# Slot weights of the token mixing made batch by batch with a running maximum, two more places in the weight ring, and an earlier sum of a head's halves on VectorE

## The chip, the core and the metric

The kernel runs on one core of a Trainium2 chip. The metric is the time of one execution on the device, in microseconds (us). Engines are named as in the profile: PE (TensorE, matmuls), PEld (its weight loads), DVE (VectorE), ACT (ScalarE), POOL (GpSimd) and SP (SyncE, which here issues all DMAs). PSUM is the memory into which PE writes; it is used in four pairs of banks, mb, xb, yb and zb, each with two halves of 512 columns.

## The reference

Three layers follow each other: causal attention with a decay for 4 batches, 8 heads, 576 tokens and head width 64; a gated MLP (512 to 2048 to 512) over the 2304 tokens; and a soft mixture of experts with 32 slots, four for each of 8 experts.

```python
# attention, per batch and head
scores = scale * q @ k.T + (cum[:, None] - cum[None, :])   # causal
attn = exp(scores - max); attn = attn / (sum(attn) + 1e-9)
x = attn @ v                       # heads side by side: (2304, 512)
# MLP
h = x @ w_in; x = (h * (1.0 / (1.0 + np.exp(-1.702 * h)))) @ w_out
# soft mixture of experts
logits = x @ phi                                  # (2304, 32)
d = np.exp(logits - logits.max(0, keepdims=True)) # over all tokens, per slot
d /= d.sum(0, keepdims=True) + 1e-09
slot_input = d.T @ x                              # the dispatch: (32, 512)
slot_out[e] = np.maximum(slot_input[e] @ w1[e], 0) @ w2[e]   # 8 experts
c = softmax of logits over the slots, per token
out = c @ slot_out
```

The maximum and the sum of `d` run over all 2304 tokens, so the dispatch needs the tokens and logits of all four batches.

## The kernel before, in words

**Order.** Each engine runs a list of steps that `batch_steps` writes out; all lists have the same steps in an order of the engine's own. Attention works head by head. While batch b is in attention, PE does the MLP of batch b-1 in between: the MLP is cut into 64 "units" of 12 matmuls of 288 columns (`unit`, L1204), and `spread_units` lays them into nine gaps (`f()`) of each head. A unit counts 1, any other step in the list counts `POST_WORK` = 0.3. Units of kind 0 make a piece of the hidden layer (ScalarE's tanh L736 and VectorE's L925 empty the bank), units of kind 1 a piece of `x2t`, the transposed output (VectorE, L930 and L932). PE writes units into the two halves of mb in turn: `bank_order` lists all users of mb, and each waits until its predecessor but one has been emptied (`wait_bank`). Batch 3's MLP runs alone at the end (`last_units`).

**After a batch's MLP.** The logits of its 576 tokens are five tiles (four of 128 tokens, one of 64). Between the first units of the next batch PE makes the logits with the slots on the partitions (step "logits", L1142; the four tiles go to four groups of 32 columns of PE, the fifth to the first group again), turns the tokens' `x2t` back to token rows (steps "token" 0 to 4, L1125, copied to `x2tok` by ScalarE, L722), and turns the logits (step "turn", L1148 and L1149, copied to `l5` by VectorE). Within later units VectorE takes the maximum per slot over the batch's tokens (`keep_maxima`), stores the logits (`keep_values`) and makes the softmax over the slots for each token (`token_max` to `token_weights`). The steps of batch 2 use banks of their own (xb, yb, zb), as attention is over.

**The tail.** After unit 61 of the last batch comes step `("post", 0)`: logits and transposes of tiles 0 and 1. After unit 63 comes `("post", 1)`: logits of tiles 2, 3 and 4, transposes of 2 and 3, the turn, the maximum over batches and over partitions (L943 to L947, with a transpose and a product on PE), the exponentials of all 20 tiles (L950, L754), their sum, and the dispatch: 20 products of 128 tokens x 32 slots x 512 columns (L1232), each in two records. Then the sum becomes a reciprocal (L964, L966), the dispatch is scaled (L968), summed over its four column groups and transposed (L1243), and copied to `slot_t` (L973). `busy` products (L1159, 9 + 3 + 14) only fill PE's waits. Each expert is then an "up" (L1256), a ReLU, two transposes (L1282), a "down" (L1295) and a transpose of the result (L1274); the first four also carry the token weights' split and transposes (`split_c`, `turn_c`). At the end 20 products (L1312) make the output, which is copied by ScalarE and VectorE and written out.

**Expert weights.** There are 16 tiles of 2 MB (an "up" and a "down" for each expert) and a ring of 10 places: four in `ring_a`, in attention's memory, free once batch 3's attention is done; five in `ring_b`, in the MLP's memory; and `ring_x`, whose memory `x2tok` (15 tiles of tokens) holds until the dispatch is done. SP loads the four of `ring_a` in eight halves under the last batch's units (where a unit's j is 2), the five of `ring_b` from eight units before the end on, `ring_x` after the dispatch, and the six others as places come free. SP's queue also carries the MLP's weights (`stage`, L497).

**The sum of a head's halves.** A head's output comes as two halves in `pv_ps` (xb). ScalarE copies one to `olow` (L707) and VectorE adds the other (L850, step "pv"). PE's transposes of the next q and k (step "qk", L1037) write the same bank and wait for `o_sum`. On VectorE this step is `late`, and stands in the slot after the head's products.

Of the kernel before, what the change touches and what calls it, by code (L numbers as in the profile page):

```python
# [64 lines left out]
LAST_POST = ((0, 1), (2, 3, 4))  # L65
RING = 4
TURN_AT = 6
SOFTMAX_AT = (8, 9, 10, 11, 18, 19, 20, 21)
SOFTMAX_EXP = 13
BUSY = (9, 3, 14)  # L70
# [28 lines left out]
def mlp_steps(m, begin, end):  # L99

    steps = []
    for u in range(begin, end):
        steps.append((0, ("unit", u)))
        if m and u == 0:
            steps.append((-1, ("logits", 0)))
        elif m and u <= QT:
            steps.append((-1, ("token", u - 1)))
        elif m and u == TURN_AT:
            steps.append((-1, ("turn", 0)))
    return steps  # L110
# [13 lines left out]
def last_units():  # L124

    m = BATCH - 1
    return (held_steps(m) + mlp_steps(m, 0, U_MLP - 2) + [(0, ("post", 0))]
            + mlp_steps(m, U_MLP - 2, U_MLP) + [(0, ("post", 1))])


def bank_order():

    order = []
    for m in range(BATCH):
        for u in range(U_MLP):
# [7 lines left out]
            elif m and u == TURN_AT:  # L143
                order.append(("turn", m - 1, 0))
    return order


def batch_steps(engine, begin, heads, following, mlp, m):
# [13 lines left out]
    for slot in range(0 if begin else 1, HEADS + 1):  # L162
# [63 lines left out]
        else:  # L226
            steps += (f() + vsplit + pt(0) + f() + score(1) + pt(1) + late + f() + score(2) + pt(2)
# [5 lines left out]
def build(nc, q, k, v, f, w_in, w_out, phi, w1, w2, out):  # L233
    ctx = ExitStack()
    with ctx:
# [14 lines left out]
        ones = sb("ones", [P, P])  # L250
        phi_sb = sb("phi_sb", [P, KM, SLOTS])
        x2_mem = ExitStack()
        x2tok = sb("x2tok", [P, 3 * QT, MODEL], F32, x2_mem)
        x2_mem.close()

        ring_x = sb("ring_x", [P, 4096])
        ct4 = sb("ct4", [P, BATCH * QT, P], F32R)
        c4 = sb("c4", [P, QT, 4, SLOTS], F32R)
        sb("x2_rest", [P, 3 * QT * MODEL - 4096 - BATCH * QT * P - QT * 4 * SLOTS])
        logits = sb("logits", [P, BATCH * QT, SLOTS])  # L260
# [3 lines left out]
        gm = sb("gm", [P, BATCH, SLOTS])  # L264
# [52 lines left out]
        x2last = sb("x2last", [P, QT, MODEL], F32, tail_a)  # L317
        ring_a = [sb(f"ring_a{i}", [P, 4096], F32, tail_a)[:, :] for i in range(4)]
        ew = sb("ew", [P, BATCH * QT, SLOTS], F32, tail_a)
# [6 lines left out]
        gmax = sb("gmax", [P, SLOTS], F32, tail_b)  # L326
        smax = sb("smax", [SLOTS, 1], F32, tail_b)
        dmax = sb("dmax", [SLOTS, SLOTS], F32, tail_b)
        sel4 = sb("sel4", [P, SLOTS], F32, tail_b)
        bmax = sb("bmax", [P, SLOTS], F32, tail_b)  # L330
        es4 = sb("es4", [P, 4, SLOTS], F32, tail_b)
        den = sb("den", [P, 1], F32, tail_b)
        rden = sb("rden", [P, 1], F32, tail_b)
        part = sb("part", [P, MODEL], F32, tail_b)
        slot_t = sb("slot_t", [P, KM, SLOTS], F32, tail_b)
        ox = sb("ox", [P, P], F32, tail_b)
        so4 = sb("so4", [P, MODEL], F32R, tail_b)
        tail_b.close()
# [994 lines left out]
```

## Time and profile before

| | |
|---|---|
| median of the timed runs | 763.99 us (762.84, 764.31, 763.99) |
| the profiled execution | 763.06 us; its span, first to last instruction, 761.3 us |
| PE | 711.8 us busy, 94% of the span |
| DVE, ACT, POOL | 444.2, 436.6, 399.2 us busy (58%, 57%, 52%) |
| granted clock of TensorE | mean 0.989 of full speed |
| DMA | 96.65 MB, mean 127 GB/s; near 400 GB/s in most of the last 90 us |
| chain that ended last | PE 77%, DVE 9%, ACT 7%, DMA 3% |

The busy times are those of the profiled execution. A busy share tells of the whole span, and the stages have different limits, so the rows below are read by stage: the first 100 us are the attention of batch 0 alone, from about 100 to 580 attention and MLP are interleaved, from about 580 to 687 the last MLP runs alone, then come the tail and the experts. A wait that the profile puts down to an engine is inferred from the last event before it.

### The profile page before, as it was taken

To read this page: it belongs to the slowest core of one execution; us is meant where nothing else is said; L and a number is where in the kernel's file an instruction comes from. 1 tells how busy PE (TensorE), PEld (TensorE's weight loads), DVE (VectorE), ACT (ScalarE), POOL (GpSimd) and SP (SyncE) were. 2 spreads that over 40 slices of the span, in tenths; PEclk is the share of its full clock that TensorE was granted. 3 is DMA by queue.
4 is the path that set the end of the run, shared out by engine and by line. 5 is a ranking of instruction groups with operands and counts; after the bars stand their busy time and mean duration, and the time that the engine had idled before them with its cause. 6 is when DMAs were issued, how large, how long until landed. Compare 5 with 4: busy or idle time off the path is not lost.

```text
span 761.3 us, 15776 instructions
## 1 busy us (share of the span) xinstructions
PE 711.8 (94%) x6027; PEld 677.7 (89%) x6027; DVE 444.2 (58%) x1255; ACT 436.6 (57%) x1031; POOL 399.2 (52%) x439
## 2 busy tenths in 40 slices
PE   3899979999999999999999999999999999998983
PEld 3888879999999998999999989999999999995652
DVE  5898857676677656675666557766542332225413
ACT  4788866575757675666666675857563344331113
POOL 3355357474747755565757554757375576530000
PEclk9999989999999999999999999999999999999997
DMA  4433323332333333233421413332113545399986
GB/s 104 107 92 107 93 67 91 86 94 82 96 95 95 95 85 91 80 111 78 113 77 48 131 45 95 95 95 80 56 56 106 167 133 198 131 362 375 396 321 248
DMA packets 96506, 96.65 MB, mean 127 GB/s; under 512 B 61296, under 2 KB 61296, under 8 KB 96432
## 3 DMA queue, kind: packets, MB, share of 16 engines
q1 hardware_dynamic: 96432, 95.66, 41.0%
q8 instruction: 48, 0.79, 0.4%
q14 instruction: 26, 0.21, 0.1%
HBM read 90.84 MB, written 4.79 MB: 126 GB/s over the span
## 4 chain that ended last, share of the span: by engine, by line
PE 77%; DVE 9%; ACT 7%; DMA 3%; issue 2%; POOL 0%; SPq 0%; DVEq 0%; POOLq 0%
PE mb L1204 52%; PE yb L1057 6%; PE zb L1076 5%; PE xb L1103 5%; DMA ring_b<-in_moe_w 2%; PE xb L1037 2%; ACT prob L689 2%; DVE ptl L844 1%; DVE prob L838 1%; ACT xh L713 1%; PE mb L1256 1%; PE yb L1059 1%; DVE kl L806 1%; DVE qs L802 1%; PE yb L1295 1%
## 5 line engine op out<-in xcount | busy, mean ns | idle before, releaser
L1204 PE MATMUL mb<-xh,wih 128*128 128x288 f32 x512 | 159.0, 310 | 7.8 <-DVE xl L855 4.3
L1204 PE MATMUL mb<-gh,woh 128*128 128x288 f32 x512 | 156.5, 306 | 3.2 <-DVE x2t L932 3.2
L1204 PE MATMUL mb<-xl,wih 128*128 128x288 f32 x512 | 151.5, 296 | 0.0
L1204 PE MATMUL mb<-xh,wil 128*128 128x288 f32 x512 | 151.4, 296 | 0.0
L1204 PE MATMUL mb<-gl,woh 128*128 128x288 f32 x512 | 150.8, 294 | 0.0
L1204 PE MATMUL mb<-gh,wol 128*128 128x288 f32 x512 | 150.8, 294 | 0.0
L643 POOL TENSOR_TENSOR gl<-hid,gh 128x288 fp32r<-128x288 f32 x128 | 105.2, 827 | 74.6 <-ACT gh L730 72.9
L925 DVE SCALAR_TENSOR_TENSOR hid<-gate,mb 128x288 f32<-128x288 f32 x128 | 57.7, 451 | 116.2 <-ACT gate L736 115.1
L660 POOL TENSOR_TENSOR wol<-stage,woh 128x512 fp32r<-128x512 f32 x64 | 82.6, 1291 | 62.2 <-ACT woh L675 62.2
L689 ACT ACTIVATE prob<-prob,m_row 64x576 f32<-64x576 f32 (+4 forms) x160 | 96.5, 604 | 32.8 <-DVE m_row L824 31.9
L660 POOL TENSOR_TENSOR wil<-stage,wih 128x512 fp32r<-128x512 f32 x64 | 82.1, 1290 | 56.6 <-ACT wih L675 56.5
L1204 PEld LDWEIGHTS mb<-xh,wih 128*128 128x128 f32 x512 | 97.0, 189 | 11.3 <-DVE hid L925 5.9
L1204 PEld LDWEIGHTS mb<-gh,woh 128*128 128x128 f32 x512 | 96.3, 188 | 4.0 <-DVE x2t L932 3.9
L736 ACT ACTIVATE gate<-mb 128x288 f32<-128x288 f32 x128 | 52.5, 410 | 81.8 <-PE mb L1204 81.4
L1204 PEld LDWEIGHTS mb<-xl,wih 128*128 128x128 f32 x512 | 97.1, 190 | 0.0
L1204 PEld LDWEIGHTS mb<-xh,wil 128*128 128x128 f32 x512 | 96.7, 189 | 0.0
L1204 PEld LDWEIGHTS mb<-gl,woh 128*128 128x128 f32 x512 | 96.3, 188 | 0.0
L1204 PEld LDWEIGHTS mb<-gh,wol 128*128 128x128 f32 x512 | 96.0, 188 | 0.0
L702 ACT CAST pth<-zb 128x512 fp32r<-128x512 f32 (+1 forms) x128 | 62.7, 490 | 48.2 <-PE zb L1076 47.2
L824 DVE CUSTOM_DVE_ANT_0 prob<-yb,cum_b 64x576 f32<-64x576 f32 (+4 forms) x160 | 83.6, 537 | 11.2 <-issue 10.4
L932 DVE SCALAR_TENSOR_TENSOR x2t<-mb,x2t 128x288 f32<-128x288 f32 x96 | 43.4, 455 | 71.0 <-PE mb L1204 70.9
L844 DVE TENSOR_TENSOR ptl<-zb,pth 128x512 fp32r<-128x512 f32 (+1 forms) x128 | 73.1, 571 | 17.9 <-ACT pth L702 17.1
(196 smaller groups left out, 1462.0 us busy)
## 6 DMA issues: line engine op xcount, KB each, us to landing
stage<-in_moe_w_in SPq DMA_DIRECT2D x64, 256.0 KB, 3.0
stage<-in_moe_w_out SPq DMA_DIRECT2D x64, 256.0 KB, 2.6
ring_a<-in_moe_w SPq DMA_DIRECT2D x16, 1024.0 KB, 7.9
ring_b<-in_moe_w SPq DMA_DIRECT2D x14, 1024.0 KB, 13.0
cum_b<-cum_dram SPq DMA_DIRECT2D x32, 288.0 KB, 3.6
qk_in<-in_q SPq DMA_DIRECT2D x32, 144.0 KB, 3.0
qk_in<-in_k SPq DMA_DIRECT2D x32, 144.0 KB, 3.4
v_in<-in_v SPq DMA_DIRECT2D x32, 128.0 KB, 3.2
```

The source lines that it names most:

```text
L643: pool.tensor_tensor(gl[:, i % FT, HALF * (i // FT):HALF * (i // FT + 1)], hid[:, i % RING, :], gh[:, i % FT, HALF * (i // FT):HALF * (i / ...
L660: pool.tensor_tensor(lo[:, t, :], stage[:, t % 2, :], hi[:, t, :].bitcast(F32), ALU.subtract).then_inc(w_lo, 1)
L689: nc.scalar.activation(prob[0:r, par, POFF[i]:POFF[i] + w], prob[0:r, par, POFF[i]:POFF[i] + w], ACT.Exp, bias=m_row[0:r, par, i:i + 1], s ...
L702: nc.scalar.copy(pth[:, lo:hi], zb[:, c % 2, 0:hi - lo]).then_inc(p_hi, 1)
L736: nc.scalar.activation(gate[:, j % RING, :], bank_of("unit", m, u)[:, 0:HALF], ACT.Tanh, scale=GATE / 2).then_inc(h_tanh, 1)
L824: nc.vector.tensor_tensor_reduce(prob[0:r, par, o:o + w], ybf[0:r, base:base + w], cum_b[0:r, par, 0:w], 1.0, 3e38, ALU.add, ALU.min, m_ro ...
L844: nc.vector.tensor_tensor(ptl[:, lo:hi], zb[:, c % 2, 0:hi - lo], pth[:, lo:hi].bitcast(F32), ALU.subtract).then_inc(p_lo, 1)
L925: nc.vector.scalar_tensor_tensor(out=hid[:, j % RING, :], in0=gate[:, j % RING, :], scalar=1.0, in1=bank[:, 0:HALF], op0=ALU.add, op1=ALU. ...
L932: nc.vector.scalar_tensor_tensor(out=dst, in0=bank[:, 0:HALF], scalar=0.5, in1=dst, op0=ALU.mult, op1=ALU.add).then_inc(unit_out, 1)
L1057: mm(ybf[:, base + k0:base + k0 + kw], qs[:, par, P * i:P * i + P], x[:, par, k0:k0 + kw], start=not last, stop=last, skip_group_check=True)
L1076: ins = tr(zb[:, c % 2, at:at + P], prob[:, par, POFF[i] + P * kt:POFF[i] + P * kt + P], swapped if back else ident)
L1204: ins = mm(bank[:, 0:HALF], a[:, t, P * (j % 4):P * (j % 4) + P], x[:, t, cols], start=(i == 0), stop=(i == 11))
```

## The change

- **Batch by batch.** For each batch the kernel takes the maximum per slot over its logits (`slot_max`), keeps the running one in `low_max` (as a negative), makes the exponentials against it with the slots on the partitions (`exponentials`, ScalarE, at unit 3), turns them (step "turn_e", after unit 7), and multiplies them with that batch's tokens (step "send", after unit 9: five products instead of 20 at the end). VectorE adds this to `acc`, scaled by `kept`, the exponential of the change of the maximum (`keep_sent`), and does the same to the sum (`keep_sum`). `x2tok` holds five tiles instead of fifteen, and every batch reuses them.
- **The tail.** The last batch's steps are three: `("post", 0)` as before, but with a wait for a fill of the unused pad in the logits' bank; `("post", 1)` before the last unit, with the first two of four transposes of tiles 2, 3 and 4 (`AHEAD`); `("post", 2)` after it. The maximum is taken straight from the logits' bank. The groups' maxima are made one over partitions by a transpose, a minimum over a row and a product (`top_row`, `row`, `top_back`), and end in `factor`, which goes with the reciprocal of the sum into `sel_f`, the operand that sums the groups. The last batch's logits are turned after the dispatch, and its token weights are made beside the first expert. The fillers are 2 + 3 + 3.
- **Ring.** Eleven places: `ring_x` first, then five in `ring_a`, then five in `ring_b`. Tile 0 is loaded in two halves while batch 1's MLP runs, tiles 1 to 5 in ten halves under the last units (every sixth unit), 6 to 10 from eight units before the end on.
- **The sum of the halves.** `late` stands directly after the first transpose group in VectorE's list, ahead of the next gap.

```diff
...
-SOFTMAX_AT = (8, 9, 10, 11, 18, 19, 20, 21)
+TURN_E_AT = 7
+SEND_AT = 9
+MAX_AT = 2
+EXP_AT = 3
+FIRST_EXPERT_AT = (18, 34)
+SEL_AT = 40
+SOFTMAX_AT = (10, 11, 18, 19, 20, 21)
-BUSY = (9, 3, 14)
+BUSY = (2, 3, 3)
...
-            + mlp_steps(m, U_MLP - 2, U_MLP) + [(0, ("post", 1))])
+    return (held_steps(m) + mlp_steps(m, 0, U_MLP - 2) + [(0, ("post", 0))] + mlp_steps(m, U_MLP - 2, U_MLP - 1)
+            + [(0, ("post", 1))] + mlp_steps(m, U_MLP - 1, U_MLP) + [(0, ("post", 2))])
...
-            steps += (f() + vsplit + pt(0) + f() + score(1) + pt(1) + late + f() + score(2) + pt(2)
+            steps += (f() + vsplit + pt(0) + (late if engine == "dve" else []) + f() + score(1) + pt(1) + f() + score(2) + pt(2)
...
# SP
-                    if last and j == 2:
+                    if isinstance(m, int) and m == 1 and u in FIRST_EXPERT_AT:
+                        load_half_expert(0, FIRST_EXPERT_AT.index(u))
+                    if last and u % 6 == 2 and u // 6 < 2 * len(ring_a):
 
                         sp.wait_ge(x_lo, 4 * BATCH)
-                        load_half_expert(u // 16, u % 16 // 8)
+                        load_half_expert(1 + u // 12, u // 6 % 2)
...
-            sp.wait_ge(t_pe, 3)
-            load_expert(NR - 1)
...
# ScalarE
+            def exponentials(m, x):
+                act.wait_ge(max_made, m + 2)
+                wait_from(act, e_turned, m)
+                nc.scalar.activation(et[:, :], x[:, 0:P + 64], ACT.Exp, bias=low_max[:, m + 1:m + 2],
+                                     accum_out=bsum[:, m:m + 1]).then_inc(e_made, 1)
+                nc.scalar.activation(kept[:, m:m + 1], low_max[:, m:m + 1], ACT.Exp, scale=-1.0,
+                                     bias=low_max[:, m + 1:m + 2]).then_inc(kept_made, 1)
...
+            act.wait_ge(top_spread, 1)
+            act.wait_ge(top_made, 1)
+            nc.scalar.activation(factor[:, :], top_back[:, 0:1], ACT.Exp, bias=top[:, 0:1]).then_inc(factor_made, 1)
+            nc.scalar.copy(x2tok[:, 3, P * AHEAD:MODEL], last_tokens[3][:, P * AHEAD:MODEL]).then_inc(token_out, 1)
...
# VectorE
+                elif st == ("post", 0):
+
+                    dve.wait_ge(acc_made, 1 + m)
+                    dve.wait_ge(lt_made, 1 + m)
+                    nc.vector.memset(last_logits[32:64, P:P + 64], -3e38)
+                    nc.vector.memset(last_logits[64:P, P:P + 64], -3e38).then_inc(lt_made, 1)
...
+            def slot_max(m, x):
+                nc.vector.tensor_reduce(bmax[:, m:m + 1], x[:, 0:P + 64], AX_X, ALU.max).then_inc(max_raw, 1)
...
+            def keep_sent(m, bank):
...
+                nc.vector.scalar_tensor_tensor(out=acc[:, :], in0=acc[:, :], scalar=kept[:, m:m + 1], in1=bank,
+                                               op0=ALU.mult, op1=ALU.add).then_inc(acc_made, 1)
...
# PE
+                elif st == ("post", 0):
+                    pe.wait_ge(unit_out, m * U_MLP + U_MLP + 2 - 4)
+                    pe.wait_ge(lt_made, 1 + m + 1)
...
+                    for i in LAST_POST[1]:
+                        turn_last(i, 0, AHEAD).then_inc(post_token, 1)
+                elif st == ("post", 2):
+                    pe.wait_ge(unit_out, m * U_MLP + U_MLP + 2 - 1)
+                    slot_logits(last_logits, LAST_POST[1], 0, KM - 1)
+                    pe.wait_ge(unit_out, m * U_MLP + U_MLP + 2)
+                    slot_logits(last_logits, LAST_POST[1], KM - 1, KM).then_inc(post_logits, 1)
...
+            def send(bank):
+                for i in range(QT):
+                    g, r = i % 4, QW[i]
+                    ins = mm(bank[32 * g:32 * g + SLOTS, :], ewt[0:r, i, :], x2tok[0:r, i, :],
+                             start=(i < 4), stop=(i in (1, 2, 3, 4)), skip_group_check=True)
+                return ins
...
+            tr(top_row[0:1, 0:P], low_max[:, m + 1:m + 2], ident[:, :]).then_inc(top_turned, 1)
+            busy(BUSY[0], last_sent)
+            pe.wait_ge(e_made, m + 1)
+            turn_slots(last_turn, et).then_inc(e_turned, 1)
+            pe.wait_ge(row_made, 2)
+            mm(top_back[:, 0:1], row[:, :, :].rearrange("o g s -> o (g s)"), ident[0:1, 0:1], start=True, stop=True
+               ).then_inc(top_spread, 1)
+            busy(BUSY[1], last_sent)
+            pe.wait_ge(ewt_made, m + 1)
+            pe.wait_ge(token_out, QT * (m + 1))
+            send(last_sent).then_inc(sent, 1)
...
+            pe.wait_ge(sel_scaled, 1)
+            pe.wait_ge(acc_made, 2 + m)
             for t in range(KM):
-                ins = mm(xb[:, 1, SLOTS * t:SLOTS * t + SLOTS], part[:, P * t:P * t + P], sel4[:, :],
+                ins = mm(slot_ps[:, SLOTS * t:SLOTS * t + SLOTS], acc[:, P * t:P * t + P], sel_f[:, :],
...
```

## Rows read from the trace of the kernel before

**Rows 1.** By stage: busy PE, PEld, DVE, ACT, POOL (records), clock, DMA share, GB/s

```profile
420.00:600.00 180.00, 177.66 (x1423) 174.57 (x1422) 99.71 (x281) 109.22 (x260) 109.01 (x115) 1.00 0.30 85
600.00:680.00 80.00, 80.00 (x606) 80.00 (x605) 24.69 (x56) 30.39 (x71) 47.52 (x47) 1.00 0.59 195
680.00:702.00 22.00, 19.17 (x182) 14.55 (x184) 10.19 (x30) 3.80 (x7) 0.00 (x0) 1.00 1.01 383
```

**Rows 2.** Timeline, heads with units: start, us, what [idle before, releaser]

```profile
202.80 0.74 DVE L850 TENSOR_TENSOR xst<-xb,olow 64x576 f32<-64x576 f32 x1
...
203.64 0.69 PE L1037 MATMUL xb<-ident,qk_in 96*128 96x96 f32 x6 [1.03 <-issue]
...
288.61 0.33 PE L1148 MATMUL mb<-ident,lt 128*128 128x128 f32 x1 [0.78 <-ACT x2tok L722]
```

**Rows 3.** Chain that ended last, hand-over: start, us, what, records

```profile
681.65 1.00 PE yb L1142 x16
...
686.91 0.47 DVE x2t L932
...
687.42 1.07 PE yb L1142 x16
688.49 1.02 PE xb L1154 x8
...
691.23 0.30 PE zb L1217
...
691.55 0.29 DVE smax L945
...
694.40 4.50 PE xb L1232 x40
698.90 0.33 PE zb L1238 x2
...
699.25 0.17 DVE den L964
...
699.64 0.76 DVE part L968
...
700.45 1.09 PE xb L1243 x8
...
701.91 1.96 PE mb L1256 x32
```

**Rows 4.** Experts: SP's and PE's timeline, last row from the chain

```profile
672.16 16.73 SPq L504 DMA_DIRECT2D ring_b<-in_moe_w  x10
...
730.97 2.34 PE L1295 MATMUL yb<-ring_a,x2last 128*4 128x128 f32 x64
...
734.87 1.91 PE L1256 MATMUL mb<-ring_b,slot_t 128*4 128x256 f32 x32 [1.20 <-DMA ring_b<-in_moe_w]
...
736.97 1.93 PE L1295 MATMUL yb<-ring_a,x2last 128*4 128x128 f32 x64
...
739.89 1.37 PE L1295 MATMUL yb<-ring_b,x2last 128*4 128x128 f32 x42 [0.28 <-DMA ring_b<-in_moe_w]
...
723.78 16.07 DMA ring_b<-in_moe_w
```

**Rows 5.** Timeline of PE at the old turn, last batch

```profile
593.84 0.27 PE L1148 MATMUL zb<-ident,lt 128*128 128x128 f32 x1
...
594.19 0.29 PE L1204 MATMUL mb<-xl,wih 128*128 128x288 f32 x1
```

**Rows 6.** ACT's groups, 680 to 704: count, busy us, mean ns, idle before

```profile
L761 ACT ACTIVATE x2last<-mb 128x256 f32<-128x256 f32 x1 | 0.4, 383 | 7.0 <-PE mb L1256 7.0
L756 ACT ACTIVATE e<-e 128x160 f32<-128x160 f32 x1 | 0.3, 336 | 2.2 <-DVE e L895 2.2
```

**Rows 7.** Busy by stage where PE stood still at the first change-over

```profile
98.00:100.00 2.00, 0.00 (x0) 0.00 (x0) 0.94 (x2) 1.16 (x3) 2.00 (x3) 0.84 0.35 76
...
104.00:106.00 2.00, 2.00 (x10) 1.98 (x10) 0.86 (x2) 1.15 (x3) 0.31 (x1) 0.50 0.00 0
```

More of the change, by code:

```diff
@@ L109, in mlp_steps @@
             steps.append((-1, ("turn", 0)))
+        elif m and u == TURN_E_AT:
+            steps.append((-1, ("turn_e", 0)))
+        elif m and u == SEND_AT:
+            steps.append((-1, ("send", 0)))
     return steps
@@ L144, in bank_order @@
                 order.append(("turn", m - 1, 0))
+            elif m and u == TURN_E_AT:
+                order.append(("turn_e", m - 1, 0))
+            elif m and u == SEND_AT:
+                order.append(("send", m - 1, 0))
     return order
@@ L461, in bank_of @@
             if m == BATCH - 2 and kind != "unit":
-                return last_tokens[i] if kind == "token" else yb[:, 0, :] if kind == "logits" else zb[:, 0, :]
+                if kind == "token":
+                    return last_tokens[i]
+                return {"logits": yb[:, 0, :], "turn": zb[:, 0, :], "turn_e": zb[:, 1, :], "send": xb[:, 0, :]}[kind]
             return mb[:, place[kind, m, i] % 2, :]
@@ L745, in step @@
                         w_split(m * 32 + 8 * pieces[0] + pieces[1] + t, pieces[1] // 4, t)
+                    if m and u == EXP_AT:
+                        exponentials(m - 1, lt)
                     if m and u == SOFTMAX_EXP:
@@ L933, in unit @@
                                                        op0=ALU.mult, op1=ALU.add).then_inc(unit_out, 1)
+                if m and u == MAX_AT:
+                    dve.wait_ge(lt_made, 1 + m)
+                    slot_max(m - 1, lt)
+                if m and u == SEND_AT + 3:
+                    keep_sum(m - 1)
+                if last and u == SEL_AT:
+                    for i in range(4):
+                        at = ident[32 * i:32 * i + 32, 32 * i:32 * i + 32]
+                        nc.vector.tensor_copy(sel4[32 * i:32 * i + 32, :], at)
+                        ins = nc.vector.tensor_copy(blk4[32 * i:32 * i + 32, :, :],
+                                                    at.unsqueeze(1).broadcast_to([32, 4, SLOTS]))
+                    ins.then_inc(sel_made, 1)
@@ L1222, in _ @@
-            busy(BUSY[2])
-            pe.wait_ge(t_act, 1)
-            pe.wait_ge(t_dve, 4)
-            pe.wait_ge(token_out, 1 + BATCH * QT)
-            nt = BATCH * QT
-            def dispatch(t):
-                x = x2tok[:, t, :] if t < 3 * QT else x2last[:, t - 3 * QT, :]
-                g = t % 4
-                return mm(xb[32 * g:32 * g + 32, 0, :], ew[:, t, :], x, start=(t < 4), stop=(t >= nt - 4))
-            for t in range(nt):
-                ins = dispatch(t)
-            ins.then_inc(t_pe, 1)
```

342 lines of the change are left out of this document (206 added, 136 removed).

## The prediction

> **What bounds the kernel now.** I read the table by stage first [rows 1]: its second number is TensorE's busy time. With heads and units together TensorE (PE) is the bound: 177.7 of 180 us from 420 to 600, then 80.0 of 80. VectorE (DVE) and ScalarE (ACT) have a third or more of each stretch free, so work added to PE there adds to the time almost one for one, and work added to the others costs nothing until PE waits for it. Next I read the waits that PE does show in that stretch [rows 2]: one of 1.03 us before the transposes of q and k at 203.64, and one of 0.78 us for ScalarE's token copies at 288.61 (the same step of the next batch shows it again: two of them). The first is put down to "issue", but VectorE's sum of a head's halves (L850) runs from 202.80 to 203.54 and PE goes on 0.1 us later, so that sum is its releaser. Then the chain of waits from 680 on [rows 3]: the last unit ends at 686.89 and the first expert starts at 701.91. These 15.0 us are a hand-over between engines, with the dispatch (20 products, 40 records, 4.50 us) as its largest piece. Last come the experts [rows 4]. The chain runs into the DMA that lands at 739.85, and that looks as if the weights set the end; but the PE rows around it show how little is lost: 1.20 us before the last "up", 0.28 before the last "down", and 0.41 within the "down" at 730.97 (2.34 us, where the one at 736.97 takes 1.93). So the weights hold the end back by 1.9 us in all, and no more can be won from them.
>
> **Part 1: work moved under the units (a cost).** Of the 20 dispatch products 15 leave the tail for the units of the second, third and last batch. A batch has five token tiles and four column groups: the rows of the old dispatch are 10 rounds of four records in 4.43 us (694.40 to about 698.83), 0.44 a round [rows 3]. Five tiles take two rounds for the first four and two more for the fifth alone: 4 x 0.44 = 1.76 us, and about 0.1 to change back to the units' shape, so 1.85. Three batches: +5.55 us. The new transposes of the exponentials cost what the old turn does. A unit's products start 0.13 us apart (606 records in 80 us [rows 1]), so without the turn at 593.84 the second product of the next unit would start at 593.97, and it starts at 594.19 [rows 5]: 0.22 each, +0.66. ScalarE gets two exponentials, a sum and two small copies a batch (0.34 us for 160 columns [rows 6], by my estimate some 1.2 in all), VectorE a maximum, a scaled sum of 512 columns (like L968's 0.76 [rows 3]) and small ones, less the two steps over l5 that go. Both have the room. But ScalarE is already late at the token copies [rows 2], and 0.75 us is put ahead of them: I take 0.2 us in each of two batches, between 0 (its idle time takes it up) and 0.75. I also worked out where the 0.3 per extra step moves the units. The steps up to the turn keep their order on PE. The turn of the exponentials comes after a head's last products, which gives VectorE more than 2 us to empty the bank before. The dispatch comes between the first two transpose groups of the next head, and there VectorE waits for it ahead of its ptl step: its scaled sum, the ptl step and the moved sum, some 0.75 each (L968, L850), stand against five transposes (0.64 at 1.02 for eight) and a unit (12 products, 1.58) on PE, plus the 0.4 until ScalarE has that unit's gate: just enough. I take nothing for it; a stall is a rival below. In the third stretch the banks are separate and nothing else runs.
>
> **Part 2: the sum of the halves sooner (a gain).** In a slot whose third gap holds no unit, PE goes straight from the scores to the q and k transposes, which wait for this sum. That is the 1.03 us at 203.64. The sum is now two steps sooner, its inputs are there (ScalarE copies them before the first pth), and VectorE's next unit finds it idle or ahead: -1.03. By my placing, the second batch's units now have such an empty gap too (fourth slot), which the change covers. Part 1 and 2: +5.55 +0.66 +0.4 -1.03 = +5.6 us. Bounds: +4.2 (ScalarE's share nothing, a round of 0.40, a second such wait gone) to +9.
>
> **Part 3: the tail.** On the clock of the trace before:
> - The first step after the units now waits for two fills of the pad in PSUM, which VectorE does only after it has emptied the preceding unit: 0.47 (as at 686.91), some 0.3 for two small instructions, hops of 0.04. PE started this step at 681.65 with no wait [rows 3]: +0.85.
> - Six of the transposes come ahead of the last unit: 6/8 of 1.02 = +0.77. The last unit ends at 688.5 instead of 686.89.
> - Nine of the twelve logit products no longer wait for it, and three do: VectorE's copy to 689.05, then 0.55, 689.6 (the whole step took 1.07 and its reader started at once: no more than 1.1).
> - Maximum of 192 columns straight from PSUM 0.4 (L945: 0.29 for 128), one-column minimum 0.17 (as L964) and hops: 690.2. Transpose to VectorE 0.32 (691.23 to 691.55). VectorE holds a 256-column copy (0.4, as ScalarE's 0.38 [rows 6]) ahead of the row's minimum, so that is 690.85 to 691.15, its spread 0.25, the one-column product 0.35: 691.75. ScalarE's factor 0.2, and its copy of 256 columns 0.38: 692.4. The path over the exponentials (0.55, turn 0.4, two copies 0.5) is there at 691.8, not last.
> - Dispatch of five tiles 1.8: 694.2. Product for the denominator 0.4 as at L1238, three small VectorE instructions 0.6: 695.2. Scaled sum 0.78, eight products 1.09 + 0.04, slot_t and start 0.37 (701.54 to 701.91): 697.5.
> So 4.4 us sooner than 701.91. Bounds: 2.9 (each of some twenty hops 0.07 more) to 5.4 (VectorE's copy and the row path overlap).
>
> **Part 4: two more places.** One megabyte-pair of weights is loaded in the second batch, the others every six units instead of eight. Each issue lies on SP's queue behind a weight stage whose successor waits for a split anyway, and DMA is busy 0.30 to 0.59 of that time [rows 1]; I take 0, at most 1 us. Ten tiles instead of twelve remain after 672.16. At 12 tiles in 67.7 us [rows 4] the last lands near 672.2 + 10 x 5.64 = 728.6, and the last "down" wants it at 738.0 - 4.4 = 733.6. So the 1.9 us go, and nothing more: -1.9. The pace of the experts is then PE's and VectorE's own, and the output behind them is as before. The token weights that VectorE now makes after the first expert's copy (four small instructions, some 1 us) lie beside 1.9 us of "down".
>
> **Sum.** +5.6 - 4.4 - 1.9 = -0.7 us. The profiled execution took 763.06 (span 761.3), the three timed runs 762.84, 763.99 and 764.31; the four average 763.55. I forecast 763.55 - 0.7 = **762.9**. The case's own range is 761.3 to 764.6 from the bounds of parts 1 and 3, which seldom fall on one side together.
>
> **The rivals.**
> - *The middle is cheaper, the hand-over shorter.* If the turn's wait of 0.78, twice, goes with the gap that the turn now has to itself, and part 3 comes out at its better bound: 763.55 + 6.6 - 1.6 - 1.0 - 5.4 - 1.9 = 760.3. For it: that wait is at one of the steps that get another gap, and the two short chains of part 3 lie on different engines. Against: PE's order up to the turn is unchanged.
> - *The banks (slower).* The new steps take places in the alternation of mb's two halves, and a unit cannot start until VectorE has read the dispatch or ScalarE the turn. VectorE must add the dispatch before its ptl step. If it comes late, each visit costs PE an evacuation, 0.4 of gate and 0.47 of VectorE: four visits in the two batches with heads, +3.5: 766.4. It decides from 0.6 us a visit on. For it: the 0.78 at an old extra step [rows 2]. Against: my placing leaves most a unit's time.
> - *The clock.* The change drops 26 filler products in the tail to 8. The granted clock was 1.0 (2.4 GHz) from 680 to 702 with PE 19.2 of 22 us busy; where PE stood still at 98 to 100 it began to fall, to 0.84 in that row, and still ran at 0.5 (1.2 GHz) from 104 to 106 [rows 7]. In the new chain PE is busy about 6.9 of 9 us with no hole over 1 us. If it falls anyway, some 6 us of PE work at half speed cost +3: 765.9. The Trainium skill (TensorE: Matmul & The Clock Gate, Part 1) says that activity releases the gate and idleness closes it, which speaks against taking fillers out; by that rule the time is this rival's 765.9, by the row of 680 to 702 it is the forecast's.
> - *The places bring nothing* (the early load delays a weight stage by what the late ones save, or the waits at 734.87 and 739.89 stay): 764.8.
>
> **How the numbers follow.** Forecast 0.42, cheaper middle 0.25, banks 0.15, clock 0.09, places 0.09. The range of 8 in 10 takes in both sides: 760.2 to 766.6. A measurement of this kernel tells about 0.2%, 1.5 us, from no change: faster is below 762.5. The forecast's case gives 0.16 of that, the cheaper middle 0.22: faster 0.38. Slower (over 765.5) are most of banks and clock, 0.18. The rest, 0.44, is the same.
>
> **What the profile after would show.** Ten dispatch records a batch, the next unit about 1.85 us after the first. No wait over 0.2 us before q and k transposes. 9.0 us from the end of the last unit to the first expert (15.0 before); the clock at 1.0 there. No wait for ring tiles. Wrong would be: PE idle rows over 0.5 us at the units after the new steps, or a clock under 1.0 in the experts.

## The result: slower by 0.9%

The changed kernel took 771.37 us (median of four executions, 769.46 to 771.86), the kernel before 764.12 (four, 762.84 to 764.31): a ratio of 1.0094, with a 95% interval of 1.0073 to 1.0114. That is slower by some 7.2 us, outside the range of 760.2 to 766.6 and on the other side of no change than the forecast. The profiled executions took 771.26 (span 769.4) and 763.06 (span 761.3), so 8.1 us more of span have to be found.

The profile after, by stage. Columns are those of [rows 1]:

```profile
602.00:682.00 80.00, 78.65 (x586) 76.45 (x585) 28.65 (x64) 31.91 (x75) 48.76 (x48) 1.00 0.55 181
682.00:702.00 20.00, 18.92 (x168) 17.56 (x166) 6.07 (x19) 4.10 (x12) 2.23 (x3) 1.00 1.00 371
708.00:752.00 44.00, 39.85 (x817) 24.83 (x818) 14.66 (x50) 6.12 (x18) 0.00 (x0) 0.97 0.74 275
```

Under the last batch's units PE was busy for all 80 us before [rows 1]; now it stands still for 1.35 of them. The chain that ended last, in the hand-over, answers to [rows 3]:

```profile
699.03 1.04 PE yb L1274 x16
700.09 0.37 DVE bmax L970
...
701.30 0.33 PE mb L1280
...
702.20 0.26 ACT factor L831
702.46 0.27 ACT x2tok L832
...
702.87 2.04 PE mb L1286 x10
704.90 0.33 PE zb L1372 x2
...
705.86 0.75 DVE acc L978
...
706.75 1.08 PE xb L1380 x8
707.85 0.30 DVE slot_t L1077
...
708.19 3.36 PE mb L1393 x32
```

The last unit ends at 699.03 and the first expert starts at 708.19: 9.16 us, where it was 15.0. But the first expert's products take 3.36 us instead of 1.96, at a granted clock of 0.50 (1.2 GHz; columns as above):

```profile
708.00:710.00 2.00, 1.81 (x20) 0.70 (x24) 1.07 (x5) 0.34 (x1) 0.00 (x0) 0.50 1.04 423
```

PE repeats most of its schedule from one execution to the next within some 0.02 us. So the starts of the same unit in two traces can be subtracted, and a step in the difference points at an edit. Some places differ without any edit: the start (up to 0.9 us), the first unit of the third batch (0 to 0.5 us), the clock, the output and, as seen below, the place of the selector copies. Units are counted from 0, as in the code. After against before:

| stretch | after minus before, us |
|---|---|
| start, up to the third unit | +0.5 |
| first batch with heads (the sum of the halves) | -0.8 |
| second batch | +3.2 |
| third batch | +3.2 |
| last batch: two turns and the send | +2.8 |
| last batch, unit 43 | +1.6 |
| hand-over, with the step after unit 61 | -4.2 |
| experts to the mix (43.64 us instead of 43.01) | +0.6 |
| mix and output (17.57 us instead of 16.38) | +1.2 |

They add up to 8.1. The five rows between the start and the hand-over are the work moved under the units: +10.0, where parts 1 and 2 forecast +5.6 and at most +9. Only the hand-over did what was forecast; the runs take the other rows apart.

### The profile page after: what moved, and what is told of

The parts are those of the page before. It is cut to its first block, busy times and chain, and to the rows that moved or that the text cites. A ratio compares the mean times of both kernels' runs of the same rounds, so it can differ in the third digit from the quotient of the medians.

```text
span 769.4 us, 15826 instructions
## 1 busy us (share of the span) xinstructions
PE 719.2 (93%) x6017; PEld 677.7 (88%) x6017; DVE 447.8 (58%) x1266; ACT 439.2 (57%) x1053; POOL 399.3 (52%) x439
## 4 chain that ended last, share of the span: by engine, by line
PE 76%; DVE 11%; ACT 8%; issue 2%; DMA 0%; POOL 0%; SPq 0%; DVEq 0%; ACTq 0%; POOLq 0%
PE mb L1349 49%; PE yb L1166 6%; PE zb L1185 5%; PE xb L1212 5%; PE mb L1393 2%; DVE prob L920 2%; ACT prob L738 2%; PE xb L1146 2%; DVE ptl L926 1%; PE yb L1432 1%; ACT xh L762 1%; DVE kl L888 1%; DVE qs L884 1%; PE yb L1168 1%; PE mb L1286 1%
```

## Experiments

Each ratio is against the kernel before as it ran beside that kernel. Its median lay between 764.1 and 765.2 us, so a difference of less than 1 us between medians of different groups of runs says little.

### The sum of the halves, alone and taken back

The first adds this one edit to the kernel before; the second takes it out of the changed kernel.

```
-            steps += (f() + vsplit + pt(0) + f() + score(1) + pt(1) + late + f() + ...
+            steps += (f() + vsplit + pt(0) + (late if engine == "dve" else []) + f() + score(1) + pt(1) + f() + ...
```

> The kernel before with one part alone: VectorE's sum of the halves stands directly after the first transpose group. By the prediction the wait of 1.03 us before the q and k transposes at 203.64 goes and nothing takes its place: 0.6 to 1.0 us less than the kernel before (763.1 to 763.5 if that is 764.1). The rival says that the sum, put ahead of a unit's evacuation, holds the bank back: then a new PE wait of about 0.4 us stands before a unit (as one at 213.16 of the changed kernel does) and the net is 0 to -0.7 us.

> The changed kernel with the sum of the halves back in its old place. By the hand placing, two more batches then have a slot with an empty third gap (fourth slot), so PE waits about 1.0 us before the q and k transposes three times instead of once: 2 to 3 us more than the changed kernel. If the change's order is what costs, it is faster than the changed kernel.

Alone: 763.98 us against 764.58, ratio 0.9994 (0.9980 to 1.0009). By the medians this can't be told from no change. In the profile of the first batch the difference of the starts falls by 1.2 us at unit 39, where the wait of 1.03 [rows 2] is gone, and 0.35 comes back at unit 43; in the middle batches nothing changes. The returned part is a wait that the changed kernel has too:

```profile
213.16 0.40 PE L1349 MATMUL mb<-gh,woh 128*128 128x288 f32 x1 [0.38 <-DVE x2t L1030]
```

The likely reason, not tested by itself, is that VectorE now does the sum where it used to empty a unit. Taken back: 773.97 us, ratio 1.0120 (1.0089 to 1.0151), 2.6 us above the changed kernel. In that kernel PE stands still ahead of the q and k transposes of the two middle batches; in the changed kernel it doesn't (PE's groups, 240 to 590 us; first the one with the sum back, then the changed kernel):

```profile
L1146 PE MATMUL xb<-ident,qk_in 96*128 96x96 f32 x90 | 10.0, 246 | 2.7 <-issue 2.7
```

```profile
L1146 PE MATMUL xb<-ident,qk_in 96*128 96x96 f32 x90 | 9.9, 246 | 0.0
```

So the edit is worth 0.8 us on its own, and some 2.0 us more (1.0 in each middle batch, net of what comes back, and without the 0.5 at the third batch's first unit) in the changed kernel, whose added steps shift a unit out of these gaps.

### The second transposes at full width

```
-                return tr(bank[0:64, P:P + SLOTS], x[0:SLOTS, P:P + 64], ident[0:SLOTS, 0:SLOTS])
+                return tr(bank[0:64, P:2 * P], x[:, P:P + 64], ident[:, :])
```

> The changed kernel, but the second product of each turn works on the whole array (128 rows, 128 columns), as in the kernel before, instead of 32 rows and 32 columns. First theory, a change of the array's shape costs: a turn delays the next unit by 0.22 us instead of 0.44 to 0.48, so 0.2 to 0.25 less for each of six turns under the units, 1.3 us in all and some 0.3 more in the tail: 1.3 to 1.7 us less. Rival, the extra delay is only the wider distance of two separate transposes: no difference.

770.03 us, ratio 1.0075 (1.0050 to 1.0099), 1.3 under the changed kernel. The changed kernel's turn of the exponentials in the last batch (PE's timeline), and the same with the wide transpose:

```profile
601.75 0.30 PE L1349 MATMUL mb<-xh,wil 128*128 128x288 f32 x1
601.88 0.27 PE L1280 MATMUL zb<-ident,et 128*128 128x128 f32 x1
602.09 0.21 PE L1281 MATMUL zb<-ident,et 32*64 32x32 f32 x1
602.23 0.40 PE L1349 MATMUL mb<-gh,woh 128*128 128x288 f32 x1
602.47 0.29 PE L1349 MATMUL mb<-gl,woh 128*128 128x288 f32 x1
```

```profile
602.42 0.27 PE L1280 MATMUL zb<-ident,et 128*128 128x128 f32 x1
602.53 0.27 PE L1281 MATMUL zb<-ident,et 128*64 128x128 f32 x1
```

A step from full shape to full shape takes 0.11 to 0.13 us. Into the 32-row, 32-column transpose it takes 0.21, out of it 0.14 and then 0.24 to the unit's second product. The turn costs 0.46 us, the wide one 0.22 to 0.24, and the units show 0.21 to 0.23 less at each of four turns (two in the last batch, one in each middle one, where the other lies beside a wait anyway). The forecast had taken 0.22 from the old turn [rows 5]. That turn has a second transpose too, in a row that the forecast didn't show, but over the whole array:

```profile
593.95 0.27 PE L1149 MATMUL zb<-ident,lt 128*64 128x128 f32 x1
```

The change made it a transpose of 32 rows and columns, in the old turn and in the new one.

### What a send costs

Two kernels change its fifth token tile, which has 64 rows and runs alone on the first column group. The first spreads its 512 columns over the four groups and gives it 128 rows, the lower 64 of them zeros; its weights are relative to the first group's maximum, so this kernel adds them at the wrong scale for the others, and serves for its time alone. The second only gives it the 128 rows.

```
+                for g in range(4):
+                    ins = mm(bank[32 * g:32 * g + SLOTS, P * g:P * g + P], ewt[:, 4, :],
+                             x2tok[:, 4, P * g:P * g + P], start=False, stop=True, ...)
```

```
-                    ins = mm(bank[32 * g:32 * g + SLOTS, :], ewt[0:r, i, :], x2tok[0:r, i, :],
+                    ins = mm(bank[32 * g:32 * g + SLOTS, :], ewt[:, i, :], x2tok[:, i, :],
```

> The changed kernel with the fifth token tile of the weighting spread over the four column groups, 128 columns of it on each, with 128 rows (the lower 64 of them zeros), instead of all 512 columns on one group with 64 rows. First theory (a send costs 2.17 us rather than the 1.85 that the sum took because its fifth tile runs alone, on one group, and in another shape of the array): the products of a send last 1.4 us instead of 2.04, each of the three sends under units costs 0.6 to 0.8 us less, the one of the hand-over as much, in all 2.4 to 3.0 us under the changed kernel, 768.4 to 769.0. Second theory (the products are bound by their weight loads and their columns alike, and loads of x2tok for four more products cost what the shape gave): each send costs 2.0 us or more, and the time is within 0.6 of 771.3.

> The changed kernel with the fifth token tile of each weighting taken over 128 rows, the lower 64 of them zeros, on the same column group as in the changed kernel. This keeps the second round of 512 columns and takes only the change of the array's shape away. First theory (the second round is the cost: spreading it took 0.75 us off each send): 0 to 0.2 us less for each send, in all 0 to 0.8 us, time 770.6 to 771.4 in the units of the first session. Second theory (the change from 128 rows to 64 and back is the cost, as it was for the transposes at 0.22 us each): 0.4 to 0.75 us less for each send, in all 1.6 to 3.0 us.

Spread: 766.80 us, ratio 1.0035 (1.0019 to 1.0052). The send in the last batch, in the changed kernel and with the fifth tile spread:

```profile
605.36 0.30 PE L1349 MATMUL mb<-gh,wol 128*128 128x288 f32 x1
605.59 2.04 PE L1286 MATMUL xb<-x2tok,ewt 128*32 128x512 f32 x10
607.56 0.40 PE L1349 MATMUL mb<-gh,woh 128*128 128x288 f32 x1
607.79 0.29 PE L1349 MATMUL mb<-gl,woh 128*128 128x288 f32 x1
```

```profile
603.64 1.06 PE L1287 MATMUL xb<-x2tok,ewt 128*32 128x512 f32 x8
604.52 0.40 PE L1290 MATMUL xb<-x2tok,ewt 128*32 128x128 f32 x8
604.85 0.40 PE L1353 MATMUL mb<-gh,woh 128*128 128x288 f32 x1
```

From the last product before the send to the second one after it: 2.43 us, less the two steps of 0.13 that are there anyway, is 2.17. The forecast had 1.85. The spread took 0.75 or 0.76 us off each of the three sends under units; the rest of the difference of the medians, 4.6 us, lies by its profile in the hand-over (0.8 us), in the experts (0.9; the clock did not fall at the first one here), in the output (0.7) and in the start. With 128 rows alone (769.94 us, ratio 1.0064, 1.0044 to 1.0083) the units show 0.12 to 0.14 us less a send. So of the 0.75 us that the spread gives a sixth is the change of rows, and the rest is the second round on one group. That kernel's median fell by 1.4 us, more than these; in its profile the step at unit 43 (next) was smaller by 1.0 us.

### The selector copies

VectorE makes eight small copies for the end (four of 32 x 32, four of 32 x 128) after unit 40 of the last batch. The prediction had no line for them. This kernel spreads them over units 58 to 61.

```
-                if last and u == SEL_AT:            # SEL_AT = 40
-                    for i in range(4):
+                if last and SEL_AT <= u < SEL_AT + 4:   # SEL_AT = 58
+                    i = u - SEL_AT
```

> The changed kernel with the eight small copies of the identity (sel4, blk4) spread over units 58 to 61, where GpSimd has nothing left to do, instead of all at unit 40. Theory: three of the copies took 1.1 to 1.2 us each because GpSimd was at a weight split, and PE then waited 1.35 us for a bank; that wait goes, the copies take 0.2 each: 1.3 to 1.5 us less than the changed kernel. Rival: the eight copies are too many for one unit whoever else runs, and four units of two copies show the same long ones.

769.09 us, ratio 1.0060 (1.0039 to 1.0080); the step of 1.6 us at unit 43 is gone. VectorE's timeline in the changed kernel, what GpSimd does meanwhile, and PE:

```profile
657.53 0.47 DVE L1040 COPY sel<-ident 32x32 f32<-32x32 f32 x1
...
658.15 1.18 DVE L1040 COPY sel<-ident 32x32 f32<-32x32 f32 x1
...
659.47 1.17 DVE L1040 COPY sel<-ident 32x32 f32<-32x32 f32 x1
...
660.78 0.18 DVE L1040 COPY sel<-ident 32x32 f32<-32x32 f32 x1
```

```profile
657.92 2.68 POOL L709 TENSOR_TENSOR wil<-stage,wih 128x512 fp32r<-128x512 f32 x2
```

```profile
661.63 0.40 PE L1349 MATMUL mb<-gh,woh 128*128 128x288 f32 x1 [1.35 <-DVE x2t L1030]
```

The same copy takes 0.18 us when GpSimd is idle and 1.17 while GpSimd subtracts 512 columns; the two slow copies end at 659.33 and 660.64, which fits the middle and the end of GpSimd's two instructions (657.92 to 660.60). The first, at 657.53, took 0.47. (The expectation spoke of three slow copies; two are.) Only the 32 x 32 copies are hit: the 32 x 128 ones between them take 0.21 or 0.22, two of them with GpSimd at work. In the kernel with the late copies, all four 32 x 32 ones take 0.16 to 0.18. The Trainium skill (SBUF — State Buffer, SBUF: two separate sides) describes one port pair that VectorE's two-port operations and GpSimd's instructions lock against each other for a whole instruction; the two copies of 1.17 and 1.18 beside 0.18 agree with it. PE waits because VectorE then empties two units late. The step is not constant: 1.6 us in five traces with the copies at this place, 1.8 in one and 0.6 in one. The late kernel also gives each unit two copies instead of eight, so how much of the step the crowding alone would bring was not separated.

### Where the output lies in memory

In the changed kernel the output tiles begin at byte 147104 of each partition of SBUF (160 beyond a multiple of 256), in the kernel before at 160768 (a multiple). One kernel pads the changed one by 96 bytes, the other the kernel before by 160.

```
+        sb("pad", [P, 24])        # the kernel before: [P, 40]
         mlp_mem = ExitStack()
```

> The changed kernel with 96 bytes of padding ahead of the region that holds the weight stages, the rings and the output tiles. Nothing else differs. In the changed kernel the output tiles (ring_a) begin at byte 147104 of each SBUF partition, which is 160 beyond a multiple of 256; in the kernel before they begin at 160768, a multiple of 256; with the padding they begin at 147200, a multiple again. First theory (the output stage is longer because the stores' SBUF side is unaligned): the 20 stores take 11.98 to 12.20 us on their queue instead of 13.27, the mean packet 79 ns instead of 84, and the time from the first product of the mix to the end 16.4 us instead of 17.6; time 0.8 to 1.2 us under the changed kernel, about 770.3. Second theory (the output stage is longer by what the earlier stages left, or by chance): the stores stay at 12.7 to 13.3 us and the time at 771.3 within 0.5.

> The mirror of the last: the kernel before with 160 bytes of padding ahead of the same region, so that its output tiles begin 160 bytes beyond a multiple of 256. First theory (alignment): its 20 stores take 12.7 to 13.3 us instead of 11.98, the stage from the mix to the end 17.2 to 17.6 us instead of 16.4, and the time is 0.8 to 1.2 us above the kernel before, about 765.1 and a ratio of 1.001 to 1.0016. Second theory: no change, a ratio of 1.000 within 0.001.

The 20 stores on SP's queue (start, us): before, after, after padded, before shifted:

```profile
746.36 11.98 SPq L589 DMA_DIRECT2D result<-ring_a  x20
```

```profile
753.12 13.27 SPq L638 DMA_DIRECT2D result<-ring_a  x20
```

```profile
752.94 12.20 SPq L639 DMA_DIRECT2D result<-ring_a  x20
```

```profile
750.45 12.85 SPq L590 DMA_DIRECT2D result<-ring_a  x20
```

All 14 traces divide the same way: 11.98 to 12.20 us in the six that start on a multiple of 256, 12.70 to 13.27 in the eight that don't. From the first product of the mix to the end they take 15.9 to 16.4 us against 16.9 to 17.6. TensorE's clock is no rival here: the kernel with the wide turns and the padded one both ran the mix at full clock, and took 12.70 and 12.20. The padded kernel took 769.76 us, ratio 1.0060 (1.0040 to 1.0081), 1.6 us under the changed one. The shifted kernel before took 767.93 us against 765.16, ratio 1.0033 (1.0019 to 1.0047): more than was expected, 2.8 us. By its profile the excess is in the waits for the weights of the experts, whose places move with the output's. PE's waits for them in the kernel before were 1.20 and 0.28 [rows 4]; shifted:

```profile
737.61 1.91 PE L1257 MATMUL mb<-ring_b,slot_t 128*4 128x256 f32 x32 [1.65 <-DMA ring_b<-in_moe_w]
...
744.28 1.93 PE L1296 MATMUL yb<-ring_b,x2last 128*4 128x128 f32 x64 [1.93 <-DMA ring_b<-in_moe_w]
```

That is 2.1 us more, beside 0.5 of output. For the weights this rests on one profile: their last eight halves land 2.79 us apart in it and 2.59 in the kernel before, but in the changed kernel's traces these steps are 2.63 to 2.91 off the boundary and 2.53 to 2.67 on it, which overlap.

The move brings a third thing that the prediction had put down to DMA. Within the "down" of the sixth expert PE stands still for a moment, in the changed kernel at 740.68:

```profile
738.65 1.49 PE L1432 MATMUL yb<-ring_x,hxt 128*4 128x128 f32 x46
740.68 0.82 PE L1432 MATMUL yb<-ring_x,hxt 128*4 128x128 f32 x18 [0.55 <-issue]
...
746.81 1.93 PE L1432 MATMUL yb<-ring_a,hxt 128*4 128x128 f32 x64 [0.26 <-DVE hxt L1106]
```

Its own weights had landed 19 us earlier. This "down" lasts 1.93 to 2.34 us in the six traces on a multiple of 256 and 2.52 to 3.22 in the eight off it, again without overlap, while the others nearly always take 1.93. What PE waits for there stays open. On the stores, the Trainium skill (DMA: Bandwidth & Descriptors, How a descriptor splits into AXI transactions) says that the first transaction of a descriptor that doesn't start on a 256-byte boundary starts at the boundary below, and that the unused bytes cost beats; the traces agree in direction, with 12.87 us in the mean against 12.16, 6% more.

### Fillers against the clock

```
-BUSY = (2, 3, 3)
+BUSY = (2, 3, 10)
             ins.then_inc(slots_summed, 1)
+            busy(4, top_back)
```

> The changed kernel with filler products on TensorE in the two idle stretches of the hand-over, ahead of the products that sum the slots (0.74 us idle) and ahead of the first expert (0.38 us idle): ten and four instead of three and none. First theory (the granted clock falls at the first experts in some executions because TensorE had idled in the hand-over): no fall in the profile, the first expert's products take 1.9 us instead of 3.36, and the median is 0.7 to 1.5 us under the changed kernel. Second theory (the fall comes by chance, whatever the hand-over holds; the kernel before and four of the kernels run so far show none, with the same gaps): the median is within 0.5 us of the changed kernel's, 771.4, with a spread of 2 us between executions as before.

771.03 us, ratio 1.0085 (1.0068 to 1.0102): no change. The clock fell all the same (columns as above, the clock is the third number from the end):

```profile
706.00:708.00 2.00, 2.00 (x16) 1.75 (x15) 1.27 (x4) 0.00 (x0) 0.00 (x0) 1.00 1.01 387
708.00:710.00 2.00, 2.00 (x20) 1.58 (x24) 0.91 (x5) 0.00 (x0) 0.00 (x0) 0.85 1.03 420
710.00:712.00 2.00, 2.00 (x25) 0.69 (x20) 0.32 (x1) 0.34 (x1) 0.00 (x0) 0.50 1.04 420
```

TensorE was busy 2.00 of 2.00 us in the row before the fall, in it and after it, and ran at 0.5 (1.2 GHz). The first expert took 3.56 us. From 702.6 to the fall PE had one idle gap of 0.22 us. So filling the gaps doesn't keep this fall off. The fall was seen in six of the fourteen profiles, one of them the kernel before with the sum sooner, whose hand-over is the old one with all its fillers; it was not seen in the kernel with the late selector copies, whose hand-over is the changed one. What sets it off stays open.

### The terms together

The first kernel combines the padding, the wide transposes, the late selector copies, the fifth tile spread (at the wrong scale, as above), the fillers, and the two pad fills of the last logits' bank issued at unit 56. The second is the same with the fifth tile on one group and 128 rows, at its own scale. The third spreads the fifth tile in the three sends under units, with the maxima and sums that this needs.

```
+                if last and u == 56:
+                    nc.vector.memset(last_logits[32:64, P:P + 64], -3e38)
+                    nc.vector.memset(last_logits[64:P, P:P + 64], -3e38).then_inc(lt_made, 1)
```

> The changed kernel with everything that the runs pointed to: the padding of 96 bytes, the second transposes at full width (-1.3 us measured), the selector copies over four later units (-1.5), the fifth tile spread over four groups (-2.4 to -3.0), the two pad fills of the last logits bank issued at unit 56 instead of after unit 61 (-0.9), and more filler products in the hand-over, which hold TensorE's granted clock at 1.0 there (0 to -1.4). First theory (the whole loss against the forecast consists of these terms): 771.4 - 1.3 - 1.5 - 2.7 - 0.9 - 1.0 - 0.7 = 763.3 us, between 761.8 and 764.5, the kernel before's 764.1 or a little under it. Second theory (some of the terms hide each other, the next wait of the hand-over taking their place): 765 to 767 us.

> The combined kernel with the fifth tile left on one column group (128 rows, lower 64 zeros) instead of spread. First theory (the terms add, and the spread was worth 0.75 us on each of four sends): 761.3 + 3.0 = 764.3 us, between 763.5 and 765.0, the time of the kernel before. Second theory (zero rows give back most of what the spread gave): 761.5 to 763.0 us.

> The combined kernel with the fifth tile spread over the four groups in the three sends under units alone, in a form that computes the reference: each group takes the fifth tile's logits (VectorE copies them to the other three groups, three small copies more a batch), so each group's maximum covers them, ScalarE takes the exponentials in four activations instead of one (three more a batch), and the fifth tile's sum is added once, by one small VectorE operation more. The send of the hand-over stays on one group. First theory (the added small work on VectorE and ScalarE lies under units): 761.3 + 0.75 for the last send = 762.0 us, between 761.3 and 763.0, 0.2 to 0.5% under the kernel before. Second theory (the copies and activations hold up a hidden tile and with it TensorE, as the selector copies did): 0.5 to 1.0 us more for each batch, 763.5 to 765.0.

The first took 761.28 us against 765.16, ratio 0.9948 (0.9928 to 0.9969), under its range even (761.8 to 764.5); in its trace the wait of 0.96 us after unit 61 is gone, the step at unit 43 too, and the last unit's end and the first expert lie 8.5 us apart. So the terms add: the medians of the five kernels with one term each lie 1.3, 2.3, 4.6, 1.6 and 0.3 us under the changed kernel, 10.1 in all, and this one 10.1 with the pad fills in it. The second took 763.83 against 764.41, ratio 0.9989 (0.9977 to 1.0001): 7.5 us under the changed kernel, and level with the kernel before. The third took 766.03, ratio 1.0019 (1.0009 to 1.0029), above even its second theory's 763.5 to 765.0, whose mechanism the trace bears out. Each send is 0.62 us cheaper, but each middle batch pays 0.36, 0.38 and 0.23 us at units 2, 5 and 6 and 0.31 at unit 15. The payment at unit 2 comes before the exponentials: it is VectorE's copies of the logits that PE waits for.

```profile
270.45 0.90 DVE L977 COPY lt<-mb 32x64 f32<-32x64 f32 x4
...
271.71 0.55 PE L1268 MATMUL mb<-ident,x2t 128*128 128x128 f32 x3 [0.20 <-DVE lt L978]
```

For the later ones the likely source is ScalarE, with its four activations and their read-outs:

```profile
277.98 0.40 ACT L826 ACTIVATE et<-lt,low_max 128x128 f32<-128x128 f32 x1
278.29 0.19 ACT L826 ACTIVATION_READ_ACCUMULATOR et<-lt,low_max 128x1 f32 x1
278.38 0.33 ACT L828 ACTIVATE et<-lt,low_max 32x64 f32<-32x64 f32 x1
278.62 0.18 ACT L828 ACTIVATION_READ_ACCUMULATOR et<-lt,low_max 32x1 f32 x1
278.81 0.35 ACT L830 ACTIVATE et<-lt,low_max 32x64 f32<-32x64 f32 x1
279.17 0.34 ACT L832 ACTIVATE et<-lt,low_max 64x64 f32<-64x64 f32 x1
```

The last three and a read-out, 1.2 us (278.38 to 279.51), stand ahead of ScalarE's other work for units and heads, and ScalarE, half idle by its share of the span, seems not to have them to give at that place. No run takes the two engines' extra work apart.

## Why the prediction was wrong, by its steps

The step that failed is part 1, the price of the work moved under the units: with part 2, which covers the same stretch, +5.6 was forecast with a bound of +9, and the runs showed +10.0. Beside it failed the sentence that put the output at no change (+1.2), and the wins at the experts (-1.9 forecast, -0.8 behind the first expert and +1.4 at it).

- **Part 1, the sends** (3 x 1.85). The mechanism was right, the size was not: 2.17 each. Its four rounds cost about what the old dispatch's did (0.43 to 0.45 each), but the changes of the array's shape, into it, to the fifth tile's 64 rows and out of it, cost 0.3 more than the 0.1 taken.
- **Part 1, the turns** (3 x 0.22). Priced at the old turn [rows 5], whose two transposes both use the whole array, though the change makes the second one 32 rows and columns. Measured 0.41 to 0.46 for each new turn, and 0.23 more for the old one in the last batch: some +0.9 over the term.
- **Part 1, ScalarE and what is around the steps** (0.4). Measured is 3.2 us for each middle batch, of which a send and a turn explain 2.6: so 0.6 a batch instead of 0.2. It lies in small shifts behind the send, of which 0.12 is a wait of PE, before unit 14; the rest wasn't taken apart. With these three, +6.6 should have been +9.2.
- **Part 1, the step that wasn't there.** The selector copies move 0.2 us instructions to VectorE under units, and nobody priced them. They cost 1.6 us in the profiled execution. The kernel before had the warning in its trace: a VectorE product over 160 columns took 1.09 us at 618.90, with GpSimd in a subtraction of 512 columns from 618.50 to 619.81.
- **Part 2** (-1.03). Right in place and sign, 0.8 in size. The forecast that it also covers a new gap in the second batch held, for the third too, and was worth more than the term: without the edit the middle batches wait 2.7 us more at these transposes, net 2.0.
- **Part 3** (-4.4). Right: -4.2, with 9.16 us for 9.0, a wait of 0.96 for 0.85 after unit 61, and a send of 2.04 for 1.8. The bank rival didn't come: behind the sends no unit waits longer than 0.13 us.
- **Part 4** (-1.9). Both waits for DMA are gone, but only the 1.20 before the last "up" was won. In place of the 0.28 before the last "down" stands a wait of 0.26 for VectorE's copy, in every trace of a changed kernel. The 0.41 within a "down" was no wait for weights, and grew: that "down" took 2.85 us instead of 2.34, which goes with the addresses as shown above. So the experts were 0.8 us faster behind the first one. The weights' last landing, forecast at 728.6, came at 742.47, since the loads start and go on with the units and experts; it was still 4.3 us ahead of its use.
- **The clock.** It was a rival at 0.09 with +3 us, and came in the profiled execution with +1.4, but fillers don't keep it off, so the rival's reason isn't borne out.
- **The other rivals.** The turn's wait of 0.78 stands at 288.34 in the changed kernel as it stood before [rows 2], so the cheaper middle fell. The two more places left no wait for weights, though they won 0.8 and not 1.9.
- **"The output behind them is as before."** The miss with the simplest cause. The instructions are the same, but the allocation that makes room for the new tiles moved the output by 160 bytes off its boundary: +1.2 in the profiled execution, 1.6 between the medians with and without padding, and up to 2.8 when it is done to the kernel before, where the weights' waits are exposed.

Against the sum of -0.7: sends +1.0, turns +0.9, around them +0.8, selector copies +1.6, the sum of the halves +0.2, hand-over +0.2, the experts +2.5 (clock 1.4, and 1.1 less won from the waits), output +1.2, start +0.5. That is +8.9, and -0.7 + 8.9 = 8.2 beside the 8.1 of the profiled executions. The clock and the start, 1.9 of it, vary between executions of the same code and aren't shown to be the change's doing. Most of the rest is a cost that one doesn't see in the rows of the kernel before until one asks what shape, what neighbour and what address the new instructions have.

## What to carry to other kernels

Moving work from an exposed hand-over to a stage that TensorE already fills pays only if the hand-over shrinks by more than the full price of the moved steps, with the changes of array shape on both sides and the second round of an odd tile in it. Price every small instruction on the side engines by what runs beside it, above all VectorE's copies from SBUF to SBUF beside GpSimd. After a change of the allocation, look at the addresses of what DMA moves before looking for a reason in the schedule.

## What the runs showed of the hardware

- Stores from SBUF that begin 160 bytes beyond a multiple of 256 took 12.70 to 13.27 us, and 11.98 to 12.20 on a multiple (14 traces, no overlap). In one profile with shifted places PE waited 3.6 us for expert weights instead of 1.5.
- In the same 14 traces one "down" of 64 products lasted 1.93 to 2.34 us with the tiles on a multiple of 256, and 2.52 to 3.22 off it; why is open.
- A 32 x 32 copy on VectorE took 0.18 us alone and 1.17 beside GpSimd's subtractions of 512 columns; the 32 x 128 copies between took 0.21.
- A turn whose second transpose has 32 rows and columns cost 0.21 to 0.23 us more, between full-array products, than one with both at full width.
- TensorE's granted clock fell to 0.5 at the end of the hand-over or in the first expert in 6 of 14 profiles, for 3.4 us in five and 6.8 in one, once with PE busy 2.00 of 2.00 us in the three rows around the fall.
